# Rebuilt opening of a linear-attention plus two-MLP kernel: Gram products to ScalarE, separate tiles for the second solve and q, weight loads moved back

### Which function is being tuned?

```python
# q, k, v: (4 batches, 8 heads, 768 steps, 48); beta: (4, 8, 768)
k_n = k / (norm(k) + 1e-6)
for t in range(768):
    kt, vt, bt = k_n[:, :, t], v[:, :, t], beta[:, :, t, None]
    y[:, :, t] = q[:, :, t] @ state
    v_old = state^T @ kt
    state = state + bt * outer(kt, vt - v_old)
x = y, laid out as 3072 tokens x 384
h = relu(x @ w_in)            # 384 -> 2048
x = (h * h) @ w_out           # 2048 -> 384
h = max(x @ w1, x @ w2, x @ w3)   # 384 -> 768 each
out = h @ w_out2              # 768 -> 384
```

### What was edited?

- Chunks 2 and 3's Gram products are scaled out of PSUM by ScalarE (16 small instructions each) during the first substitution, and not by VectorE after it.
- The second solve has tiles of its own, filled with the unit matrix by ScalarE, so its blocks are loaded without a wait for cycle 0's inverse to be stored. GpSimd does no weight splits any more before it.
- The second chunk's q has a tile of its own (`qa1`), so `qk(1)` and its masking come before the first `x_block`.
- In the opening, `su(0)` stands ahead of the first y; the first y is made in an order of its own and `k_s(1)` no longer waits for its copies. The second y makes heads 6 and 7 first, and its copies are shared by ScalarE and VectorE. `sums(2)`/`norms(2)` come before `take_fd(0)`.
- Weight pieces 0 and 1 are loaded after cycle 0's inverse, pieces 6 and 7 after cycle 1's. Pieces 0 and 1 get their low parts on VectorE in parts.
- `load_kg` (k for chunk 4 and later) is issued by ScalarE.
- `x_block` has its own slot: 10 in the first cycle (8 before), 4 as before later.

```diff
-FIRST_PLAN = Plan(1, 8, 11, 13, 16, 19, 21, 24, 25, 26, 28)
-LATER_PLAN = Plan(1, 4, 7, 9, 12, 15, 17, 20, 23, 26, 29)
+FIRST_PLAN = Plan(1, 7, 10, 13, 15, 18, 21, 23, 26, 27, 28, 29)      # third is x_even
+LATER_PLAN = Plan(1, 4, 4, 7, 9, 12, 15, 17, 20, 23, 26, 29)
...
+    HIGH_AT = {0: 2, 1: 3, 2: 4, 3: 5, 8: 6, 9: 7}
...
@@ SyncE, load_blocks(i)
-                    sp.wait_ge(s.ns_stored, 16 * i)
+                    if i > 1:
+                        sp.wait_ge(s.ns_stored, 16 * i)
@@ SyncE, opening, after store_blocks(1, ...)
             load_blocks(0)
-            load_v(0)
-            sp.wait_ge(s.qa_zero, 1)
             load_k_late(0)
             load_q(0)
-            load_swapped(0)
             load_k_first(2)
             load_k_first(3)
             store_beside(0, s.o0_stored)
             store_beside(1, s.o0_stored)
+            load_q(1)
+            load_v(0)
+            load_swapped(0)
+            load_k(1)
+            load_k_late(1)
+            load_ob(0)
+            load_ob(1)
+            sp.wait_ge(s.cg_ready, 3)
+            store_blocks(2, BLOCKS, s.b_stored)
+            sp.wait_ge(s.cg_ready, 4)
+            store_blocks(3, BLOCKS, s.b_stored)
+            sp.dma_start(rows_of[2][:], kn[2]).then_inc(s.rows_in2, 16)
             sp.wait_ge(s.nz_zero, 1)
             load_kn(0)
+            load_f1(0)
+            load_f1(1)
+            sp.wait_ge(s.fz_zero, 2)
+            load_fz(1)
+            load_blocks(1)
+            load_v(1)
             load_piece(0)
             load_piece(1)
...
@@ SyncE, cycle 0, after load_inverse(3)
+                    sp.wait_ge(s.ns_stored, 32)
+                    load_piece(6)
+                    load_piece(7)
@@ GpSimd
-            for i in range(POOL_LOW):
-                split_low(i)
-            for g in range(1, CYCLES):
+            pool.wait_ge(s.unit1_ready, 2)
+            pool.wait_ge(s.solb1_in, 16)
+            substitute(pool, nc.gpsimd, s.sol_link, 0, sol_b1, sol_f1, (d.sol_tmp[:],), one, s.solved)
+            for g in range(2, CYCLES):
                 solve(g)
@@ TensorE, opening
-            for c in range(4):
-                kk(c, 2 * c)
+            kk(0, 0)
+            kk(1, 2)
             qk(0, 0)
+            kk(2, 4)
+            kk(3, 6)
+            qk(1, 4)
             x_block(0, 2)
             x_block(1, 3)
             g_block(0, 2)
             f_d(0)
             g_block(1, 3)
             pe.wait_ge(s.sw_zero, 1)
-            y(0)
             su(0)
+            first_y()
             k_s(1)
-            qk(1, 0)
             f_d(1)
-            y(1)
+            second_y()
             su(1)
@@ VectorE, opening, after the first substitute
-            take_kk(2, 4)
-            take_kk(3, 6)
             scale_v(0)
             take_qk(0, 0)
-            take_fd(0)
-            scale_v(1)
-            take_su(0)
-            take_ks(1)
-            take_qk(1, 0)
-            take_fd(1)
-            split_low(2)
+            take_qk(1, 4)
             sums(2)
             norms(2)
+            scale_v(1)
+            take_fd(0)
+            take_su(0)
+            split_low(0, 0, 1)
+            take_ks(1)
+            split_low(0, 1, 2)
+            take_fd(1)
+            split_low(0, 2, 3)
+            split_low(1, 0, 2)
+            dve.wait_ge(s.y_done, 2)
+            dve.wait_ge(s.y_ready, 3)
+            nc.vector.tensor_copy(x_parts[half(1, HD), :, :, 1, :], y_parts[half(1, HD)]).then_inc(s.y_late, 1)
@@ ScalarE
+            def take_kk(c, b0):
...
+                for u in range(PAIRS):
+                    at = c * PAIRS + u
+                    ins = nc.scalar.activation(cg_of[c][:, u, :], squares(b0)[:, u, :], ACT.Copy, scale=d.c_all[:, at:at + 1])
...
             root(1)
-            split_high(0)
+            clear(qa1[:].rearrange("p h u t -> p (h u t)"), s.qa_zero)
...
+            take_kk(2, 4)
+            take_kk(3, 6)
             act.wait_ge(s.solved, 1)
             act.dma_start(dram_n[0].rearrange("c b s p j i -> (c b s p) j i"), d.sol_b[:]).then_inc(s.ns_stored, 16)
             act.dma_start(dram_f[0].rearrange("c b s p j i -> (c b s p) j i"), d.sol_f[:]).then_inc(s.fs_stored, 16)
-            split_high(1)
             act.wait_ge(s.fs_stored, 16)
...
             take_x(0, 2)
+            root(2)
             take_g(0, 2)
             take_x(1, 3)
-            split_high(2)
             take_g(1, 3)
-            take_y(0)
-            root(2)
-            take_y(1)
-            act.wait_ge(s.y_ready, 4)
+            split_high(0)
+            first_take_y()
+            split_high(1)
+            load_kg(4)
+            act.wait_ge(s.y67_done, 1)
+            nc.scalar.activation(d.y67[:, :, 1, :], both_y[:, KD * BATCH * CH:].rearrange("p (b t) -> p b t", b=BATCH), ACT.Copy).then_inc(s.y_ready, 1)
+            act.wait_ge(s.y_ready, 3)
             place_half(nc.scalar, 0, 0)
+            act.wait_ge(s.y_done, 2)
+            nc.scalar.activation(x_parts[half(0, HD), :, :, 1, :], y_parts[half(0, HD)], ACT.Copy).then_inc(s.y_ready, 1)
```

More of the change, by code:

```diff
@@ L163, in build @@
     rows_of = [*first["rows_first"], rows, rows, rows]
+    qa1, sol_b1, sol_f1 = first["qa1"], first["sol_b1"], first["sol_f1"]
     zero, one = d.units_t[:, 0:1], d.units_t[:, 1:2]
@@ L503, in _ @@
             load_swapped(2)
-            for i in range(5, FIRST_WB):
-                load_piece(i)
+            load_piece(5)
             def load_inverse(c):
@@ L651, in qk @@
                         k = d.kd[rows_at, g, :] if late else d.kz[rows_at, at, :]
-                        last = nc.tensor.matmul(bank[half(1 - r), b0 + late, g * CH:(g + 1) * CH], k, d.qa[rows_at, r, at, :], start=True, stop=True)
+                        last = nc.tensor.matmul(bank[half(1 - r), b0 + late, g * CH:(g + 1) * CH], k, qa_of(c)[rows_at, r, at, :], start=True, stop=True)
                 last.then_inc(s.qk_done, 1)
@@ L663, in k_s @@
                         at = slot(h, j)
-                        last = nc.tensor.matmul(thin_out(6, r * ROWS + j, h), d.kz[half(r), at, :], sw_of(r, at)[half(r)], start=True, stop=True)
+                        last = nc.tensor.matmul(thin_out(0 if c == 1 else 6, r * ROWS + j, h), d.kz[half(r), at, :], sw_of(r, at)[half(r)], start=True, stop=True)
                 last.then_inc(s.ks_done, 1)
@@ L725, in f_d, with y_product, first_y_out, first_y @@
                 last.then_inc(s.fd_done, 1)
+            def y_product(c, u, h, part):
+                r, at = u // ROWS, slot(h, u % ROWS)
+                return nc.tensor.matmul(y_out(h, u), sw_of(r, at, CH)[part], qa_of(c)[part, r, at, :], start=True, stop=True)
+            def first_y_out(r, j, h):
+                at = j % BP * 2 + j // BP
+                return bank[half(h, HD), 6 + r, at * CH:(at + 1) * CH]
+            def first_y():
+                pe.wait_ge(s.cg_ready, 4)
+                pe.wait_ge(s.w_ready, 2)
+                pe.wait_ge(s.a_ready, 2)
+                for j in range(ROWS):
+                    for r, h in TILES:
+                        at = slot(h, j)
+                        last = nc.tensor.matmul(first_y_out(r, j, h), sw_of(r, at)[half(1 - r)], d.qa[half(1 - r), r, at, :], start=True, stop=True)
+                last.then_inc(s.y_done, 1)
+            def second_y():
+                pe.wait_ge(s.y_ready, 2)
+                pe.wait_ge(s.w_ready, 4)
+                for at in (3, 2, 0, 1):
+                    for u in range(at, PAIRS, BP):
+                        for h in range(2):
+                            last = y_product(1, u, h, slice(0, P))
+                    if at == 2:
+                        last.then_inc(s.y67_done, 1)
+                last.then_inc(s.y_done, 1)
             def y(c):
@@ L729, in y @@
                 pe.wait_ge(s.a_ready, 2 * (c + 1))
[L730 to L733, removed]
                 for u in range(PAIRS):
                     for h in range(2):
-                        r, at = u // ROWS, slot(h, u % ROWS)
-                        last = nc.tensor.matmul(y_out(h, u), sw_of(r, at, CH), d.qa[:, r, at, :], start=True, stop=True)
+                        last = y_product(c, u, h, slice(0, P))
                 last.then_inc(s.y_done, 1)
@@ L1123, in take_g, with first_take_y @@
                                          ACT.Copy, scale=-1.0).then_inc(s.g_ready, 1)
+            def first_take_y():
+                act.wait_ge(s.y_done, 1)
+                for r in range(2):
+                    ins = nc.scalar.activation(x_parts[:, :, 2 * r:2 * r + 2, 0, :],
+                                               bank[:, 6 + r, 0:2 * KD * CH].rearrange("p (k b t) -> p k b t", k=KD, b=2), ACT.Copy)
+                ins.then_inc(s.y_ready, 1)
+                nc.scalar.activation(d.y67[:, :, 0, :].rearrange("p (r b) t -> p r b t", r=2),
+                                     bank[:, 6:8, 2 * KD * CH:].rearrange("p r (b t) -> p r b t", b=2), ACT.Copy).then_inc(s.y_ready, 1)
             def take_y(c):
```

(6 more changed lines are left out.)

162 lines of the change are left out of this document (86 added, 76 removed).

### What does the profiler show before the change?

One profiled execution on the slowest core, in us unless ns is written; L12 is line 12 of the kernel. 1 busy time (PEld: TensorE's weight loads), 2 busy tenths in 40 slices (PEclk: granted clock), 3 DMA queues, 4 the chain that ended last, 5 costly groups with the idle time before them and its releaser, 6 DMA issues.

```text
span 907.7 us, 20998 instructions
## 1 busy us (share of the span) xinstructions
PE 829.9 (91%) x9148; PEld 702.9 (77%) x9148; DVE 440.8 (49%) x664; ACT 265.4 (29%) x465; POOL 262.2 (29%) x370
## 2 busy tenths in 40 slices
PE   1265779999999999999999999999999999999998
PEld 1155558878888788878888888878988888898988
DVE  8935756675666465646355444443223241323231
ACT  3111433233224223332243335441222122122221
POOL 3059608823960693078100004420000000000000
PEclk8556889999999999999999999999999999999999
DMA  7989875176445345523613052101010102020000
GB/s 191 196 167 220 182 159 130 53 167 151 115 121 109 100 116 135 109 70 80 144 46 90 11 157 69 53 27 45 27 43 18 53 1 70 1 70 0 35 1 35
DMA packets 136348, 81.00 MB, mean 89 GB/s; under 512 B 97600, under 2 KB 118080, under 8 KB 136256
## 3 DMA queue, kind: packets, MB, share of 16 engines
q1 hardware_dynamic: 133472, 77.46, 35.5%
q10 hardware_dynamic: 2784, 2.20, 0.8%
HBM read 57.90 MB, written 20.45 MB: 86 GB/s over the span
## 4 chain that ended last, share of the span: by engine, by line
PE 77%; SPq 7%; DVE 6%; POOL 5%; DMA 4%; issue 2%; ACT 1%; ACTq 0%; DVEq 0%
PE psum L73 23%; PE psum L77 23%; PE psum L74 23%; POOL sol_tmp L108 2%; POOL sol_f L114 2%; PE psum L737 2%; SPq L373 2%; SPq L415 1%; PE psum L664 1%; DVE sol_f L114 1%; PE psum L744 1%; PE psum L652 1%; PE psum L723 1%; PE psum L673 1%; PE psum L668 1%
## 5 line engine op out<-in xcount | busy, mean ns | idle before, releaser
L1058 DVE TENSOR_TENSOR sq<-relu 128x512 f32<-128x512 f32 x96 | 75.6, 788 | 126.4 <-ACT relu L1203 125.8
L108 POOL TENSOR_TENSOR sol_tmp<-sol_b,sol_f 128x31 f32<-128x31 f32 (+15 forms) x155 | 97.0, 626 | 111.2 <-DMA sol_b<-dram_b 99.4
L77 PE MATMUL psum<-x_lo,wb 128*128 128x512 f32 x324 | 126.1, 389 | 0.0
L74 PE MATMUL psum<-x_hi,wb 128*128 128x512 f32 x324 | 126.1, 389 | 0.0
L73 PE MATMUL psum<-x_hi,wb 128*128 128x512 f32 x324 | 126.0, 389 | 0.0
L73 PE MATMUL psum<-x_hi,win 128*128 128x512 f32 x288 | 116.8, 405 | 6.8 <-ACT x_hi L1193 5.4
L77 PE MATMUL psum<-x_lo,win 128*128 128x512 f32 x288 | 113.8, 395 | 2.1 <-DVE x_lo L1047 1.3
L73 PE MATMUL psum<-sq_hi,wout 128*128 128x512 f32 x288 | 114.7, 398 | 1.0 <-DVE sq_lo L1063 1.0
L1203 ACT ACTIVATE relu<-psum 128x512 f32<-128x512 f32 x96 | 57.3, 597 | 194.3 <-PE psum L77 194.2
L74 PE MATMUL psum<-x_hi,win 128*128 128x512 f32 x288 | 113.7, 395 | 0.0
L77 PE MATMUL psum<-sq_lo,wout 128*128 128x512 f32 x288 | 112.7, 391 | 0.0
(11 more groups left out here) (106 smaller groups left out, 1217.3 us busy)
## 6 DMA issues: line engine op xcount, KB each, us to landing
kz<-in_kT SPq DMA_DIRECT2D x24, 192.0 KB, 3.7
v_t<-in_vn SPq DMA_DIRECT2D x12, 384.0 KB, 3.6
qa<-in_qT SPq DMA_DIRECT2D x24, 192.0 KB, 3.7
nz<-in_kn SPq DMA_DIRECT2D x24, 192.0 KB, 4.8
x2T<-x SPq DMA_DIRECT2D x6, 768.0 KB, 4.1
x_raw<-x2T SPq DMA_DIRECT2D x6, 768.0 KB, 4.7
out_dram<-o_t SPq DMA_DIRECT2D x24, 192.0 KB, 1.9
raw_wb<-in_w SPq DMA_DIRECT2D x18, 192.0 KB, 4.3
```

The lines of the kernel that those rows point to most:

```text
L74: nc.tensor.matmul(out, lhs_lo, rhs_hi, start=False, stop=False)
L77: return nc.tensor.matmul(out, lhs_hi, rhs_lo, start=False, stop=last)
L108: taken.append(linked(ops.tensor_tensor(tmp, b[:, 0:r, r:r + 1].broadcast_to(shape), f[:, r:r + 1, c0:c1].broadcast_to(shape), ALU.mult)))
L1058: nc.vector.tensor_tensor(d.sq[:], d.relu[:], d.relu[:], ALU.mult).then_inc(s.sq_ready, 1)
```

### How long did it take before?

| | before |
|---|---|
| time, median of 3 (lowest to highest) | 910.07 us (906.46 to 910.63) |
| the profiled execution, its time | 909.55 us |
| its span | 907.7 us |
| PE busy | 829.9 us (91%) |
| DVE busy | 440.8 us (49%) |
| ACT busy | 265.4 us (29%) |
| POOL busy | 262.2 us (29%) |
| first MLP matmul starts at | 96.41 us |

### What did the forecast say?

The prediction took TensorE as nearly full from the first MLP matmul on, leaving only the serial opening and the 6.18 us hole to win: 910 - 14 - 5 = 891 us, with a range of 884 to 902 us.

### Did it help?

New time over old: 1.0045, so close to no change.

| | before | after |
|---|---|---|
| time, median | 909.39 us (906.46 to 911.88, 9 executions) | 913.37 us (911.64 to 914.28, 9 executions) |
| ratio after / before | | 1.0045, 95% interval 1.0031 to 1.0059 |
| the profiled execution's own time | 909.55 us | 913.37 us |
| its span | 907.7 us | 911.6 us |
| PE / DVE / ACT / POOL busy | 829.9 / 440.8 / 265.4 / 262.2 us | 831.5 / 447.3 / 275.5 / 255.7 us |

What follows compares the result with a forecast made beforehand.

Steps and rivals of the forecast that it cites:

- From the first MLP matmul on TensorE is nearly full, so only two things can be won.: TensorE, busy 99.61 of 100 us: only an earlier first MLP matmul (96.41 us) and the 6.18 us hole can gain.
- The sum 910 - 14 - 5: Whole kernel: 14 us won in the opening and about 5 us at the hole, giving 891 us.
- The opening, 14 us: Serial chain before the MLP: links of 6, 4, 2.5 and 1.5 us go, first MLP matmul near 82 us.
- ScalarE's wait of 10.59 us: about 6 us.: Opening: ScalarE stood 10.59 us behind a weight piece's load, k_s(1) waited 6.76 us; removing this wins about 6 us.
- The hole of 6.18 us, about 5 to be won.: TensorE at 123.62 us, waiting for the second inverse: solve ends near 98 us, not 108.2; about 5 us go.
- The cost of ScalarE's k issues, at most 1 us.: ScalarE's k issues, 0.5 us each between MLP copies, and the 32 small instructions cost at most 1 us in all.
- The strongest way to slower: Late weights unsplit when the MLP wants them, second inverse no earlier behind other DMAs: 916 us; slower had chance 0.03.
- the 0.92 for faster: Whole kernel: chance 0.92 that the change makes it faster by over 0.5%.

Runs made afterwards that it cites:

- the late plan in the second cycle: Changed kernel, third cycle's attention spread over the second cycle's MLP at later slots (Gram product 7, x_block 10, k_s 13; not 4, 4, 7): 914.03 us, ratio 1.0039.
- The best kernels here: Changed kernel with weight pieces 6 and 7 issued behind the third solve's load, alone or with further reordering of loads and stores: medians 903.19 to 904.36 us.

### Why was the prediction wrong?

**The main cause.** The kernel took 913.4 us against 909.4 because the third 32x32 solve on GpSimd was not helped: it starts at 138.2 us (136.7 before) and ends at 189.3 us (184.5 before), while the MLP of the second cycle, 9.8 us ahead at its start, soon needs what hangs on it. TensorE then waits 5.98 us at k_s and 5.2 us in three smaller waits around it (1.7 us in all before), runs 10.3 us at half clock, and goes from 9.8 us ahead to 3.2 us behind within six MLP steps, which take 48.2 us and not 35.2. The third solve ended 6.5 us ahead of the start of these steps in the kernel before, and 8.1 us behind it after the change. The solve's start is held by SyncE, which issues in program order: the change puts the loads of weight pieces 6 and 7 (4.8 us of issuing) right ahead of the stores that this solve's load needs. With the pieces moved behind that load alone the kernel took 903.7 us, 9.7 below the changed one, and the six steps took 36.1 us. With ten 64-byte loads put in the pieces' place it took 916.3 us and the wait at k_s was back, so a delay of the queue is enough to make it. That run does not show that the traffic of the pieces costs nothing: its ten loads delayed the solve by 12.0 us and not by 5.4, and 4.4 us of the rise came before the second cycle.

**"From the first MLP matmul on TensorE is nearly full, so only two things can be won."** This is the step that failed. A full TensorE in the kernel before (99.61 of 100 us) was taken as proof that nothing else was near the limit. It was full because the chain of solves arrived just in time. The same ten tiny loads ahead of chunk 5's stores in the kernel before put the third solve 12.2 us later and the start of the second cycle's MLP 7.5 us later; for the 4.7 us between them the next six steps took 5.3 us more, and the kernel in all 10.9. Work that arrives just in time becomes the limit as soon as the rest is moved up. The sum 910 - 14 - 5 had no term for it, and it cost 13.0 us. By the profiled executions the sum missed by 23 us (19 forecast as a gain, 4 measured as a loss): these 13, and 9.5 in the opening.

**The opening, 14 us, measured 4.5.** The MLP begins at 91.9 us against 96.4. The chain from x_block to the first MLP matmul did get shorter, by 7.4 us (44.1 to 36.7). With weight pieces 0 and 1 loaded early again it was 12.7 us shorter (31.4), near what was forecast, but x_block began at 63.3 us. So the size was lost in two places. x_block starts 2.95 us later than before, and the four loads it waits for took a median of 6.6 us to land (3.2 us before); with 1.2 MB of rows and nz taken from ahead of them they took 2.7 to 3.0 us, though SyncE then issued them later. And TensorE's pauses inside groups of small matmuls (6.2 us in three, 1.2 us with pieces 0 and 1 early) grew beside the weight loads. They always stand behind the same matmul of a group (the 26th of su, the 24th of y) whatever the DMA load. The three pauses are 127 matmuls apart, which makes 254 instructions with their weight loads, and by the packet records of the trace a 16 KB instruction packet starts 2.5 to 3.0 us before TensorE goes on. In the two kernels with the ten tiny loads such a packet took 3.7 and 3.4 us, where in all others the median is about 1.1 us and the longest 2.1 us, and TensorE paused 2.99 and 3.73 us beside it. So waiting for instructions is likely; it was not shown by taking the fetches away. The Trainium skill, page "DMA: Bandwidth & Descriptors", section "Queues, rings and completion order", says that on each DMA engine descriptors of one issuing engine are consumed in ring order; the landing times agree. The Trainium skill, page "Runtime: NRT & Kernel Launch", section "Instruction fetch mechanics", says that instructions are streamed in blocks of 256 (16 KiB) at a cost that is mostly hidden. The page of the profile after has such packets:

```profile
q8 instruction: 72, 1.18, 0.5%
```

1.18 MB in 72 packets is 16.4 KB each, which agrees with the size. If the pauses are such fetches, they are not hidden here: 1.39 to 2.71 us each, among small matmuls beside weight loads.

**"ScalarE's wait of 10.59 us: about 6 us."** Not so by itself. In the kernel before, with the split moved out of the way, k_s began 4.7 us earlier, the second q product then waited 6.85 us for its load, and the MLP started no sooner (97.4 us). Two waits stood side by side; only the change's separate q tile takes the other away.

**The hole of 6.18 us, about 5 to be won.** The size was right: the hole is gone, and the lead grows from 4.5 us at the first MLP matmul to 9.8 us at the second cycle's start, by 5.3 us. But the reason was wrong. The second solve ended 1.9 us earlier, not 10 (106.3 against 108.2 us; it began at 60.9 against 62.7 us, as its load left SyncE's queue at 55.7 us, behind everything else). The rest is SyncE, which stored the inverse 2.7 us after the solve's end and not 8 us.

**The cost of ScalarE's k issues, at most 1 us.** Given back to SyncE they changed nothing measurable (913.8 against 913.4 us).

**The strongest way to slower** was said to be a second inverse that comes no earlier, with weights late, ending at 916 us. The mechanism was of the right kind, one inverse too early: it is the third that held, and the weights held it by their place in the queue and not by being late themselves. The measured time, 0.45% slower, falls among the outcomes within 0.5%, which had a chance of 0.05; the 0.92 for faster was far too much.

**What stays open.** The third solve takes 51.1 us in the changed kernel, 47.8 before, and 46.8 to 50.6 us in the variants; the difference is part of the loss and its cause was not tested. How much of the 9.7 us between the places of the weight pieces is their traffic, and how much the delay of the queue, was not separated. Nor is it settled why the late plan in the second cycle, which removes the wait in its profile, gives 908 to 918 us when it is timed. Pieces 6 and 7 cannot simply go back to where the kernel before loaded them, since their space now holds the second solve's own tiles; that was not run. The best kernels here, 903.2 to 904.4 us, lie about 12 us above the forecast and gain nothing from a still earlier solve or a still earlier MLP, and what limits them was not looked for.

### What carries over to other kernels?

When a change moves a bottleneck engine's work earlier, list what that engine will need next from slow side chains, and compare their arrival with the new time of need: an engine without idle time says nothing about their slack, but a few dummy instructions ahead of one of them measure it, if the profile is read for what else they held up. Treat an in-order issuing queue as an engine of its own: put the loads that nothing waits for behind those that start the longest chain. And a wait in the profile is worth only its difference to the next wait behind it.

### What did the runs show of the hardware?

- Ten loads of 64 bytes from DRAM to DRAM held SyncE's queue for 9.33 us in one kernel and 6.26 us in another: 0.59 us each, but one of them 3.66 us, against 0.43 us for many a single load of 192 KB in the same traces. Small size made them no cheaper to issue.
- They were not harmless to others: beside them 16 KB instruction packets took 3.4 to 3.7 us (at most 2.1 us in all other kernels), and TensorE paused 2.99 and 3.73 us in the middle of a group of small matmuls.
- Four stores of 64 KB blocks took 1.93 to 7.45 us to issue; what made the difference was not tested.
- TensorE paused 1.4 to 2.7 us at fixed places of its instruction stream, 127 matmuls apart, beside weight loads, and 0.8 us, not at all and 0.4 us at the same places when the weight loads of pieces 0 and 1 were elsewhere.
- Waits in a full stretch were followed by 1.2 GHz, so they cost more than their length. After the 6.18 us hole of the kernel before the granted clock was 0.50 from 121.4 to 128.2 us; with the 5.98 us wait of the changed kernel it was 0.50 from 210.4 to 220.7 us, and the same 621 matmuls were busy 36.9 us and not 33.5.
